# Probabilities turned as pairs of 64-row blocks in two row groups of the array

### Which function is being tuned?

```python
# q, k, v: (4, 8, 576, 64)
rel = pos[:, None] - pos[None, :]
mask = (rel >= 0) & (rel < 128)
scores = np.where(mask, q @ k.T / 8 + slopes * -abs(rel), -1e9)
attn = np.exp(scores - scores.max(-1)); attn /= attn.sum(-1) + 1e-9
x = (attn @ v)                       # as 2304 tokens x 512
h = x @ w_in                         # 512 -> 2048
x = (h * np.clip(h + 3, 0, 6) / 6) @ w_out
expert = argmax(normed(x) @ normed(emb).T / tau)
out[mask_e] = gate * (np.maximum(x[mask_e] @ w1[e], 0) @ w2[e])
```

### Which lines change?

In whole 128-row steps from the fourth on, each turn of 128 rows x 128 columns is replaced by two of 64 rows, one in each row group of the array, and each row group writes to a bank of its own. The two banks become one tensor. ScalarE waits for all turns of a step before its first copy, and puts the two halves together as it copies.

```diff
-        ps_s = [bank(f"ps_s{i}") for i in range(2)]
+        ps_ss = ctx.enter_context(nc.psum_tensor("ps_s", [P, 2, 512], F32))
+        ps_s = [ps_ss[:, i, :] for i in range(2)]
...
+        def by_rows(s):
+
+            return s >= EARLY and rows(place(s)[0]) == P
...
                 at = P if i else 0
+                if by_rows(s):
+
+                    blocks = [(hh, at) for hh in range(2)] + [(hh, 0) for hh in range(2) if i] + [(hh, P + at) for hh in range(2)]
+                    for n, (hh, col) in enumerate(blocks):
+                        for h, r in enumerate((slice(0, HP), slice(HP, P))):
+                            last = pe.transpose(ps_ss[:, h, n * HP:(n + 1) * HP], a[r, hh, col:col + P], ident[r, r])
+                        if n == len(blocks) - 3:
+                            last.then_inc(pe_t0, 1)
+                    last.then_inc(pe_t, 1)
+                    return
...
                 for j in range(2):
-                    act.wait_ge((pe_t0, pe_t)[j], s + 1)
+                    act.wait_ge((pe_t0, pe_t)[j or by_rows(s)], s + 1)
                     bank = turned_in(s)[j]
                     n = 2 if j or i == 0 else 4
-                    if R == P:
+                    if by_rows(s):
+                        before = 0 if j == 0 else 4 if i else 2
+                        src = ps_ss[:, :, before * HP:(before + n) * HP].rearrange("p h (n r) -> p h n r", r=HP)
+                        last = act.copy(pT[j][:, 0:n, :].rearrange("p n (h r) -> p h n r", r=HP), src)
+                    elif R == P:
```

### Where does the old version spend its time?

The page is one execution under the profiler, slowest core; times in us unless marked ns, Lnnn a source line. Parts: engine busy times, 40 slices in busy tenths (PEclk is TensorE's granted clock), DMA queues, the critical chain, the costliest instruction groups (busy, mean ns, idle before and its releaser), DMA issues.

```text
span 836.8 us, 18599 instructions
## 1 busy us (share of the span) xinstructions
PE 823.3 (98%) x6533; PEld 707.0 (84%) x6533; DVE 477.9 (57%) x1469; ACT 395.8 (47%) x1057; POOL 241.5 (29%) x261
## 2 busy tenths in 40 slices
PE   7999999999999999999999999999999999999996
PEld 6888888888888888888888888888888888888885
DVE  7765575665766656756565578776543445554000
ACT  5674555545455455554554337533434334343442
POOL 5992000000000000000000101386665656666432
PEclk9999999999999999999999999999999999999999
DMA  8764211102112111121100026575555444552100
GB/s 243 226 190 152 77 52 58 33 15 76 52 41 69 33 40 51 52 76 35 32 13 2 27 88 168 167 224 176 165 161 169 128 140 140 164 157 66 50 14 11
DMA packets 54427, 80.18 MB, mean 96 GB/s; under 512 B 11752, under 2 KB 28136, under 8 KB 54210
## 3 DMA queue, kind: packets, MB, share of 16 engines
q1 hardware_dynamic: 47986, 67.57, 26.6%
q0 software_dynamic: 4000, 11.29, 4.2%
q10 hardware_dynamic: 2352, 0.14, 0.3%
HBM read 69.51 MB, written 11.30 MB: 97 GB/s over the span
## 4 chain that ended last, share of the span: by engine, by line
PE 94%; DMA 2%; DVE 2%; issue 0%; ACT 0%; SPq 0%; POOL 0%; POOLq 0%; ACTq 0%; DVEq 0%
PE ps_h L852 24%; PE ps_y L869 22%; PE ps_h L1004 16%; PE ps_s L1033 15%; PE ps_out L797 4%; PE ps_s L755 3%; PE ps_y L1028 3%; PE ps_out L1033 1%; PE ps_out L956 1%; DMA y_scratch<-gate_tok 1%; PE ps_s L774 1%; DMA arena<-in_k 1%; PE ps_s L780 1%; PE ps_s L777 1%; DMA en_all<-y_scratch,gather_ids 0%
## 5 line engine op out<-in xcount | busy, mean ns | idle before, releaser
L852 PE MATMUL ps_h<-x_hi,win_hi 128*128 128x256 f32 x576 | 165.6, 295 | 0.1
L852 PE MATMUL ps_h<-x_lo,win_hi 128*128 128x256 f32 x576 | 158.5, 283 | 0.0
L852 PE MATMUL ps_h<-x_hi,win_lo 128*128 128x256 f32 x576 | 158.3, 283 | 0.0
L1160 ACT CAST gated_hi<-gated 128x256 fp32r<-128x256 f32 x144 | 58.5, 406 | 138.3 <-PE ps_y L869 98.4
L1428 DVE TENSOR_TENSOR gated_lo<-gated,gated_hi 128x256 fp32r<-128x256 f32 x144 | 64.6, 449 | 101.9 <-ACT gated_hi L1160 101.9
L852 PEld LDWEIGHTS ps_h<-x_hi,win_hi 128*128 128x128 f32 x576 | 107.8, 190 | 8.3 <-issue 2.7
L869 PE MATMUL ps_y<-wout_hi,gated_hi 128*128 128x512 f32 x288 | 114.1, 396 | 0.0
L869 PE MATMUL ps_y<-wout_hi,gated_lo 128*128 128x512 f32 x288 | 113.8, 395 | 0.0
L628 POOL MEMSET arena<- 128x64 bf16 x2 | 0.2, 151 | 390.8 <-DVE x_lo L1402 390.8
L869 PE MATMUL ps_y<-wout_lo,gated_hi 128*128 128x512 f32 x288 | 112.1, 389 | 0.0
L852 PEld LDWEIGHTS ps_h<-x_hi,win_lo 128*128 128x128 f32 x576 | 107.9, 191 | 2.3
(11 more groups left out here) (241 smaller groups left out, 1563.7 us busy)
## 6 DMA issues: line engine op xcount, KB each, us to landing
arena<-in_moe_w SPq DMA_DIRECT2D x64, 512.0 KB, 4.2
arena<-in_v SPq DMA_DIRECT2D x40, 128.0 KB, 3.2
y_scratch<-y_sb SPq DMA_DIRECT2D x9, 512.0 KB, 3.8
en_all<-in_moe_w_in SPq DMA_DIRECT2D x16, 256.0 KB, 3.9
arena<-in_v SPq DMA_DIRECT2D x16, 256.0 KB, 3.2
en_all<-in_moe_w_out SPq DMA_DIRECT2D x16, 256.0 KB, 3.9
arena<-in_q SPq DMA_DIRECT2D x31, 128.0 KB, 2.4
arena<-in_k SPq DMA_DIRECT2D x31, 128.0 KB, 2.9
```

Source lines behind the costliest of these rows:

```text
L852: last = pe.matmul(ps_h[m % 2][:, 0:TB], a[:, c, w], r[:, c, x], start=n == 0, stop=n == 3 * KC - 1)
L1160: act.copy(gh[m % 2][:], gate[:]).then_inc(act_gh, 1)
```

### What were the times without the change?

| What | Before |
|---|---|
| Time, median of 3 runs | 839.72 us (838.03 to 843.18) |
| Span of the profiled execution | 836.8 us |
| TensorE matmuls | 823.3 us busy, 98% |
| TensorE weight loads | 707.0 us busy, 84%, beside the matmuls |
| VectorE / ScalarE / GpSimd busy | 57% / 47% / 29% |
| Chain that ended last | TensorE 94%; lines 774, 777 and 780 (the turns) 1% each |
| TensorE's waits for other engines between 22 and 460 us | 0.2 us, once |
| Turns of whole 128-row steps from the fourth step on | L774 x56, L777 x44, L780 x56 |

### What did the forecast say?

TensorE's time per step was taken as the only bound from 22 to 460 us. 22 x 0.06 + 6 x 0.1 = +1.9 us, which better packing might give back, led to 841.0 us, between 836.5 and 847.

### Faster or slower?

The kernel needs nearly the same time, 0.29% more.

| What | Before | After |
|---|---|---|
| Time, median of 17 runs each, same chips | 842.15 us | 844.92 us |
| Ratio, 95% interval | | 1.0029 (1.0016 to 1.0043) |
| Span of the profiled execution | 836.8 us | 839.8 us |
| TensorE matmul instructions | 6533 | 6689 |
| TensorE weight loads busy | 707.0 us | 700.2 us |

The change made the kernel slower by 0.29%, some 2.4 us (842.15 x 0.0029; the interval gives 1.3 to 3.6 us). There are 156 more matmul instructions: of the 28 whole steps behind the first four, 22 have six more turns and 6 have four more.

The account below looks back on a forecast made before the run.

Parts of the forecast that it names:

- the sum: 22 six-turn steps at 0.06 us and 6 four-turn steps at 0.1 us longer on TensorE, together +1.9 us.
- TensorE alone sets the time in this stretch: From 22 us to 460 us TensorE hardly waits, ScalarE and VectorE have slack; only TensorE's time per step counts.
- A new six-turn step will look like the old tail step: Whole six-turn steps would match the 64-row tail step's 1.06 us instead of 1.00 us: 0.06 us longer.
- Better packing of the first pair: At the first pair of half turns in a step, tighter packing could give back as much as the 1.9 us.
- What the change removes is columns: In the 28 whole steps each half turn streams 64 columns instead of 128; weight loads and two shape changes are added.
- Four-turn steps lose some 0.1 us: The 6 whole steps with four turns each take some 0.1 us longer, estimated from the tail steps.
- The spacing of 75 ns taken from the tail: Four 64-row turns in a tail step took 0.30 us, 75 ns each, in one row group.
- The second row group runs beside the first: Paired half turns likely overlap wholly, as 40 score records on 64x64 tiles took 0.88 us, 22 ns apart.
- The other ends of the range: Half-turn pairs share start-up: 835 us (faster by over 1%: 3%); pairs run in sequence: about 853 us (slower: 7%).
- ScalarE's later first copy costs nothing: ScalarE's first copy waits under 0.4 us longer for the last turn; its products come microseconds later, so nothing is counted.

### Why was the prediction right, and which term was too small?

The forecast was 841.0 us, 1.3 us above the median it started from, with most of the chance on a time within 1%. Measured was a ratio of 1.0029 (1.0016 to 1.0043), 844.92 us beside 842.15 us, a loss of about 2.4 us. The forecast started from 839.72 us, so it is the ratio and not the 844.92 us that it has to be held against. Direction and size held: the sum was 1.9 us, and the blocks that changed account for 2.2 us.

**Main cause.** The half turns did run in pairs and each pair was cheaper than a full turn, 0.063 us against 0.108 us, but each step now changes the array from 128x128 to 64x128 and back, which costs about 0.3 us: 0.33 us by the blocks of the changed kernel, 0.29 us when a single 64-row turn was put ahead of otherwise unchanged full turns (that alone took the kernel from 839.0 to 848.79 us in 28 steps). Sixteen 8-column products that stand between wide ones in the full shape, in the experts of the kernel before, show no such price, so it is the shape and not the shortness. Six pairs earn 6 x 0.045 = 0.27 us, four earn 0.18 us. The rest is the loss: 0.06 us in each of 21 steps and 0.15 us in each of 6, 2.2 us in sum (the first of the 28 steps lies amid other waits and did not grow).

In the trace the price goes together with a weight load that no longer runs ahead: with full turns the first turn's weights started loading 0.23 us before the turn, beside the 512-column product; with half turns the load began only with the turn, 0.32 us after that product's start, and the same on the way back. The Trainium skill, "TensorEngine Tiling (Array Packing)", Tiling Modes, says that changing the tiling mode drains TensorE while different tiles of one mode can load and multiply in parallel. The trace agrees on the second (the two turns of a pair start 3 to 4 ns apart) and is in keeping with the first, and it gives the change of shape a price, some 0.3 us for there and back. That the array runs empty in between is not shown: the ends of matmuls in the trace are modelled.

**Step by step.**

- *TensorE alone sets the time in this stretch.* Right. From 30 us to 460 us it waits for nobody, before and after, and the differences of the blocks add up to the loss; the 0.9 us that it waits between 22 and 30 us after the change had no part in it, since at 36.8 us the two kernels are level.
- *A new six-turn step will look like the old tail step, which had six half turns in one row group: 0.06 us longer.* Right: 1.06 us against 1.00 us. It was a whole block measured with its shape changes in it, so nothing had to be assumed about their price.
- *Better packing of the first pair could give the 1.9 us back*, for which the forecast stood at 1.3 us. It gave nothing back: the second pair starts 0.11 us after the first, as the second turn of the tail step starts 0.11 us after its first, and the block is as long as the tail's.
- *What the change removes is columns.* Not borne out as the source of the saving: the 16 products with 8 columns in the full shape start 0.111 us apart, no closer than full turns with 128 columns at 0.108 us. Their operands are others, so what makes a half turn cheaper stays open.
- *Four-turn steps lose some 0.1 us.* This is the term that was too small: 0.15 us. The spacing of 75 ns taken from the tail held part of the start-up. Within a run of turns it is about 63 ns, so leaving out two pairs saves only 0.13 us where leaving out two full turns saves 0.22 us. The six steps cost 0.9 us in place of 0.6.
- *The second row group runs beside the first.* Right, and shown: the two turns of a pair start 3 to 4 ns apart, and the same turns ordered by row group, which leaves six of the twelve to run alone, made the six-turn block 0.17 us longer and the kernel 845.49 us against 839.0.
- *The other ends of the range.* Had the pairs shared most of the 75 ns, the time would have been 835 us; they don't, a row group needs about 60 ns for each of its turns. Had they run one after the other, 853 us; they overlap.
- *ScalarE's later first copy costs nothing.* Right: with that wait alone the kernel took 839.05 us beside 839.23 us.

**Break-even.** 0.33 / 0.045 is between seven and eight turns per stay in the narrow shape. With every turn done twice, twelve and eight a step, the half-turn form took 851.59 us and the full form 855.97 us, and the stretch with eight turns took 1.18 us in place of 1.22 us: the same code wins once the shape change is spread over more turns.

### What carries over to other kernels?

Count the changes of the array's shape before counting columns: here a visit to a narrower shape cost about 0.3 us, whatever stood in it, while a pair of half turns saved 0.045 us. Splitting into row groups pays where many such instructions stand together, more than seven 128x128 float32 turns in this case, and not where a handful is scattered between full-width products. A whole block of the new shape that already stands somewhere in the trace, ends included, is a better price than a sum of single instructions.

### What did the hardware show beyond expectation?

TensorE started turns of the second row group ahead of turns of the first that stood before them in the program: with six turns of one group followed by six of the other, the first of the second group began together with the third of the first (four had begun by 248.31 us, two by 248.29 us), past three that were still waiting. That the order really changed is told by the signal on the first group's sixth turn: in all 22 such steps the ninth start carries it. With four and four the signal's turn, the first group's fourth, is the seventh to start, so the second group began right behind the first group's first turn, and the block was nearly as long as with alternating turns, 0.94 against 0.93 us. In both orders three turns had been passed when the second group began. So strict alternation isn't needed for the overlap here, only nearness.
